# Holding back nineteen of twenty-five row gathers until the first expert product is done

## What was changed

Pool's loop over the gathers gets one wait. Gathers 0 to 5 are issued as before; ahead of gather 6 Pool waits until `h_ready` is 3, which is when both halves of tile 0's first product are done. Gathers 6 to 24 follow in the same loop.

```diff
@@ -591,8 +591,10 @@
             pool.wait_ge(tables_ready, 1)
             for u in range(2):
                 pool.wait_ge(x_stored[u], 16 * (BP // 2) + 1)
-            AHEAD = 3
+            AHEAD, AT_ONCE = 3, 6
             for t in range(TILES + AHEAD):
+                if t == AT_ONCE:
+                    pool.wait_ge(h_ready, 3)
                 if t < TILES:
                     nc.gpsimd.indirect_dma_start(xg[:, t, :], None, x_rows, bass.IndirectOffsetOnAxis(ap=slot_token[:, t:t + 1], axis=0)).then_inc(x_gather[t % 4], 16)
                 if t >= AHEAD:
```

## The computation

```python
# B, S, D, E, F = 4, 576, 512, 8, 1024; x is the output of the attention
for b in range(B):
    prev_e = -1
    for s in range(S):
        fresh_e = int(np.argmax(logits[b, s]))
        if s == 0 or local_gate[b, s] < 0.5:
            e = fresh_e
        else:
            e = prev_e if prev_e >= 0 else fresh_e
        prev_e = e
        ...
        h = np.maximum(x[b, s] @ w1[e], 0.0)
        out[b, s] = p[e] * (h @ w2[e])
```

## Baseline

| | |
|---|---|
| median of three runs | 707.43 us |
| profiled execution, its own time | 705.36 us |
| its span in the trace | 703.6 us |
| TensorE busy | 663.9 us, 94% |
| Pool busy | 367.2 us, 52% |
| VectorE busy | 282.9 us, 40% |
| ScalarE busy | 213.6 us, 30% |

### One profiled run, no edit

The page is one execution under the profiler, slowest core; times in us unless marked ns, Lnnn a source line. Parts: engine busy times, 40 slices in busy tenths (PEclk is TensorE's granted clock), DMA queues, the critical chain, the costliest instruction groups (busy, mean ns, idle before and its releaser), DMA issues.

```text
span 703.6 us, 13404 instructions
## 1 busy us (share of the span) xinstructions
PE 663.9 (94%) x4325; PEld 552.8 (79%) x4326; DVE 282.9 (40%) x603; ACT 213.6 (30%) x500; POOL 367.2 (52%) x227
## 2 busy tenths in 40 slices
PE   7999999982499999999999999997999999999997
PEld 6777777781388888888888888875998998998996
DVE  4666566670123332432333322234556057037041
ACT  2555554300122212222122222233444145244212
POOL 3654565067259999999898980989302002000000
PEclk9999999987599999999999999999999999999999
DMA  9998895126464434343343430342202102200102
GB/s 274 324 293 260 262 247 178 35 78 208 133 232 145 134 134 149 134 149 134 115 139 133 149 134 15 108 138 62 61 4 88 46 1 60 75 1 1 61 1 75
DMA packets 59064, 87.41 MB, mean 124 GB/s; under 512 B 5440, under 2 KB 32352, under 8 KB 58912
## 3 DMA queue, kind: packets, MB, share of 16 engines
q1 hardware_dynamic: 40592, 63.43, 28.8%
q0 software_dynamic: 3440, 11.27, 5.6%
q10 hardware_dynamic: 14992, 12.16, 5.5%
HBM read 70.84 MB, written 17.84 MB: 126 GB/s over the span
## 4 chain that ended last, share of the span: by engine, by line
PE 88%; another core or an unknown queue 4%; DVE 3%; ACT 2%; issue 1%; DMA 1%; POOL 0%; SPq 0%; ACTq 0%; DVEq 0%; POOLq 0%
PE ps L835 32%; PE ps L825 22%; PE ps L761 5%; PE ps L715 4%; PE ps L729 3%; PE ps L872 3%; PE ps L832 3%; PE ps L836 2%; PE ps L747 2%; PE ps L742 2%; PE ps L823 2%; PE ps L826 2%; PE ps L853 1%; PE ps L1009 1%
## 5 line engine op out<-in xcount | busy, mean ns | idle before, releaser
L618 POOL TENSOR_TENSOR w_lo<-stage,w_hi 128x1024 f32 x48 | 115.1, 2398 | 8.0 <-POOL w_hi L616 8.0
L616 POOL TENSOR_TENSOR w_hi<-stage,zero 128x1024 f32 x48 | 92.6, 1929 | 23.7 <-DMA stage<-in_w 19.0
L825 PE MATMUL ps<-w_lo,w_hi 128*128 128x288 f32 (+1 forms) x252 | 86.0, 341 | 0.0
L835 PE MATMUL ps<-w_lo,xt_hi 128*128 x184 | 73.2, 398 | 0.0
L835 PE MATMUL ps<-w_lo,ht_hi 128*128 x184 | 72.8, 396 | 0.0
L1102 ACT ACTIVATE h_sb<-ps 128x512 f32<-128x512 f32 x50 | 29.7, 598 | 127.8 <-PE ps L836 98.7
L572 POOL TENSOR_TENSOR q_blocks<-q_in,consts_sb 64x576 f32<-64x576 f32 x30 | 42.1, 1403 | 49.1 <-PE ps L747 41.4
L1415 DVE TENSOR_TENSOR xt_lo<-ps,xt_hi 128x512 fp32r<-128x512 f32 x25 | 17.3, 692 | 120.8 <-ACT xt_hi L1095 120.8
L1108 ACT CAST ht_hi<-ps 128x512 fp32r<-128x512 f32 x50 | 27.0, 591 | 125.8 <-PE ps L872 120.2
L825 PE MATMUL ps<-w_hi,w_lo 128*128 128x288 f32 (+1 forms) x189 | 64.6, 342 | 0.0
L825 PE MATMUL ps<-w_hi 128*128 128x288 f32 (+1 forms) x189 | 64.6, 342 | 0.0
(11 more groups left out here) (208 smaller groups left out, 1490.3 us busy)
## 6 DMA issues: line engine op xcount, KB each, us to landing
stage<-in_w SPq DMA_DIRECT2D x64, 512.0 KB, 3.6
y_slots<-y_sb ACTq DMA_DIRECT2D x25, 256.0 KB
q_in<-in_q_t SPq DMA_DIRECT2D x16, 288.0 KB, 4.5
k_in<-in_k_t SPq DMA_DIRECT2D x16, 288.0 KB, 5.2
v_in<-in_v_n SPq DMA_DIRECT2D x16, 288.0 KB, 6.1
x_rows<-x_sb ACTq DMA_DIRECT2D x16, 288.0 KB, 3.7
out<-out_sb SPq DMA_DIRECT2D x16, 256.0 KB, 2.0
kn_in<-in_k_n SPq DMA_DIRECT2D x16, 240.0 KB, 5.1
```

Source lines behind the costliest of these rows:

```text
L616: nc.gpsimd.tensor_tensor(hi, stage[:, j % HP, :], zero[:, 0:1].broadcast_to([P, PIECE]), ALU.add).then_inc(hi_done, 1)
L618: nc.gpsimd.tensor_tensor(lo, stage[:, j % HP, :], hi.bitcast(F32), ALU.subtract).then_inc(split_done, 1)
L825: nc.tensor.matmul(to, *p, start=False, stop=False)
L835: nc.tensor.matmul(to, *p, start=False, stop=False)
```

## On the chip

Faster: a run takes 2.8% less time than it did.

The kernel takes 687.4 us, the median of eight runs (685.9 to 690.85), against 707.37 us before, also of eight (706.5 to 709.67). The ratio is 0.9719, with a 95% interval of 0.9697 to 0.9742: 20.0 us less. The profiled execution took 687.86 us, with a span of 686.1 us.

The account below looks back on a forecast made before the run. Where the change acts, neither TensorE nor DMA was taken to bound the kernel. From 707.37 us, 22.5 us gained at tile 1's product, less 0 to 3 for Pool's later splits; full gain 685 to 688, forecast 687, range 682 to 711.

Parts of the forecast that it names:

- The stretch is bound by neither TensorE nor DMA: Around tile 0's first product, where the change acts, neither TensorE nor DMA was taken to bound the kernel.
- The flood of gathers holds up wake-ups or code of the other engines: Reading of the delays of 25.21 and 3.66 us at tile 0's two halves, which end as the 25 gathers do.
- The two halves are taken up at about 160 and 162.5 us: ScalarE takes up tile 0's first-product halves then, instead of at 180.7 and 185.0 us.
- the product of tile 1 gains 22.5 us: Tile 1's product starts near 164.7 us instead of 187.18, 2.2 us after the second half is taken up.
- Nineteen gathers last until about 187 us: On Pool, the gathers after the wait run at 1.29 us each until about 187, and land until 190.
- the first weight split comes 10 us earlier at most: Pool's first weight split, at 200.62 us before, gains about 12 us less than TensorE does.
- That costs 0 to 3 us: Loss expected from Pool's weight splits gaining less than TensorE; small because later splits run ahead of their tiles.
- the nineteen gathers block the others again, 710 us: Rival: engines blocked until 190 instead of 185 us, kernel ends about 3 us later; slower in all had chance 0.26.
- a stall catches one later step, 692 to 703 us: Rival: a stall catches only one later step, leaving 692 to 703 us; no chance of its own given.

## Review

### Why the prediction came out right, and which step of it missed

**Main cause.** Ahead of the change, 25 indirect gathers issued by Pool 1.25 to 1.29 us apart held up TensorE's finished-signals. TensorE ended the two halves of tile 0's first product at 159.5 and 162.3 us, and the increments that tell of it were recorded at 180.71 and 184.98; ScalarE's relus started at 180.73 and 185.01, and TensorE stood idle for 18.5 us, in which its granted clock fell from 1.00 (2.4 GHz) to 0.50 (1.2 GHz). Breaking the run of gathers after six lets the signals out: the relus now start at 162.88 and 165.68, within 0.1 us of the products' ends, the clock stays at 1.00 from 160 us on, and the kernel takes 687.4 us instead of 707.37, 20.0 us less.

**The stretch is bound by neither TensorE nor DMA.** Right, and the runs narrow it. With gathers of a quarter of the bytes the DMA share between 170 and 180 us fell from 0.70 and 0.61 to 0.29 and 0.25, and the kernel stayed at 707.72 us. With plain transfers of the full size from the same queue, one every 1.19 us, no signal was late, and one run took 684.04 us. With gathers 2.0 us apart and two at most in flight no signal of tile 0 was late either.

**The flood of gathers holds up wake-ups or code of the other engines.** Half right. The flood does it, but what it holds up is on TensorE's side: in the stall VectorE and ScalarE traded signals in rounds of 0.61 us, and small matmuls that waited for nothing started 0.7 to 2.8 us apart. The code of ScalarE and VectorE was there in time: they ran those rounds. The Trainium skill, page "Runtime: NRT & Kernel Launch", section "Instruction fetch mechanics", says that each sequencer fetches its code in blocks of 16 KiB over a DMA queue of its own, at a cost that is mostly hidden. The trace agrees as far as it shows it: one 16 KB instruction packet at 189 us before and one at 170 us after, each while TensorE was in tile 1's product, and none at the times when ScalarE and VectorE were released.

The signals came in the order of the work and in a burst at its end (184.98, 185.02 and 185.08 us for the last three of the four that were stuck). The Trainium skill, page "TensorE: Matmul & The Clock Gate", section "The cost: per-tile semaphore tail", says of matmuls packed into one array that they complete in program order and that their increments are written one after another. The order agrees with the trace here; a wait of 21.2 us for one increment is this case's own number.

**The two halves are taken up at about 160 and 162.5 us, and the product of tile 1 gains 22.5 us.** Right. Counted from the first gather, the relus come after 10.3 and 13.1 us (forecast 10.3 and 12.8), and the product of tile 1 starts 22.1 us sooner.

**Nineteen gathers last until about 187 us, and the first weight split comes 10 us earlier at most.** This step missed. Counted from the first gather, the forecast has the gathers end at 37.3 us and the split start at 40.9; measured, the last gather was issued at 43.1 and the split started at 50.7, only 0.2 us earlier than before. Of the 9.8 us between forecast and run, 5.8 lie ahead of the last issue, most of them since the nineteen ran from 165.91 to 195.63, 1.65 us apart and not 1.29. The other 4.0 lie behind it: Pool's wait for the last landing ended 5.4 us after the issue, and reading the tile limits of the expert took it 2.2 more.

The forecast moved TensorE forward and left the rest of the machine where it was. But the end of the stall also released the list transfers, and behind them SyncE's seven fills of the slot buffer (from 170.55 instead of 189.83) and the loads of expert 2's weights (from 176.16 instead of 194.60). They now fall among the gathers, at a DMA share of 0.92 to 1.02 between 170 and 190 us. That they are what spaces the gathers out is read from this coincidence; no run takes them away.

The forecast was right to look at the gathers, but they were not what the split had waited for: before the change Pool had all gathers landed at 185.02 and the limits read at 186.8, and then waited until 194.41 for TensorE to be done with the buffer of the expert two before, and until 200.31 for the weights to be loaded. Both of these hung on TensorE's late signals. With them gone, the gathers themselves became what the split waits for.

**That costs 0 to 3 us.** It cost 2.0 us, but not for the reason given, and that it fell into the range is partly luck. Before the change the fourth piece of expert 2's weights was ready at 218.48, 20.5 us ahead of the product that needs it; a TensorE that gains only 12 us on Pool, as forecast, would have paid nothing. It gained 22.3 on the fourth piece (19.7 us earlier itself, the piece 2.6 later, at 221.09), and waited. Matched instruction by instruction with the trace of before, TensorE is 19.7 us early just ahead of that wait and 17.7 us behind it. The sum closes, counted from the first gather: 22.1 us gained at the start of tile 1's product, 1.3 more since its first matmuls no longer run at half the clock, 0.9 less for short gaps in the second product of tile 0, 2.0 less for the wait: 20.5, and 20.3 between the ends of the two traces. The medians say 20.0. With gathers held to two in flight the same wait became the main cost: the fourth piece came 13.9 us later than before, and 22 us gained at tile 1 left 4 at the end (702.18 against 706.5 us).

**The rivals: the nineteen gathers block the others again, 710 us; or a stall catches one later step, 692 to 703 us.** The second happened as a mechanism and not at its price. The second relu of tile 1 started at 177.76, 4.0 us after its product's end. It cost almost nothing, because TensorE had the second product of tile 0 to run and got stuck nowhere but for gaps of 0.4 us and less. The signals came while the gathers had a pause, between those at 175.46 and 179.08. What the change buys is thus a break placed where TensorE has nothing else to do. With the break after twelve gathers instead of six the kernel took 690.18 us, and the first relu, counted from the first gather, came 6.9 us later.

**Open:** by which path gathers hold TensorE's reports. It takes the indirect form, and the bytes and the number of packets don't matter. With a gather every 2.0 us and two in flight nothing is held up, and with one every 1.25 us and up to four it is; pace and number in flight weren't separated. Nor was Pool's making of the descriptors (0.95 us busy for a gather, 0.54 for a plain transfer) from their way through the DMA engines. Where TensorE's signals were held up, most of the gathers' own increments are missing from the trace too: 96 of 400 were recorded before the change, and all 400 with plain transfers. That points to the way on which increments reach their semaphores or the record, and no run follows it up. Each run here was recorded, so none shows the hold-up without a recording.

### What to carry to other kernels

When a program on one core shows a wait ended by "another core or an unknown queue", or "remote", look up when the work waited for had ended: if long before, the signal was late and not the work. If dense indirect gathers run at that time, let out only those that the next steps need, and put the break where the consumers have nothing else to do; keeping only two in flight also freed the signals here, but delays whatever stands behind the gathers in the same queue. And when a stall is removed, move every engine that waited behind it forward on paper, not only the one on the path: their transfers will meet the ones that are already there. For each engine off the path, look up which of its waits ended last; here Pool's was the weight load before the change and the gathers after it.

### What the runs showed of the hardware that was not expected

- A TensorE increment can reach its semaphore 21 to 25 us after the matmul's end (21.2 and 22.6 us before the change, 25.2 us with gathers of a quarter of the bytes), while a round trip between VectorE and ScalarE, with two copies in it, takes 0.61 us.
- TensorE's own pace suffers: small independent matmuls that increment nothing ran 0.22 us apart after the stall (18 in 4.0 us, at a granted clock of 0.50) and started 0.7 to 2.8 us apart in it, most of them at the same clock.
- Under dense indirect gathers most of the gathers' increments leave no record: 96 of 400 before the change, against 400 of 400 for plain transfers of the same size and shape.
- A gather of 128 rows keeps Pool's pace of 1.25 us whether a row has 2048 or 512 bytes. A plain transfer of the same shape kept Pool busy for 0.54 us instead of 0.95.
